# Attention output built transposed, with values and state as weights, and four dense matmuls at the head of each chunk

**Trace summary.** The page is one execution under the profiler, slowest core; times in us unless marked ns, Lnnn a source line. Parts: engine busy times, 40 slices in busy tenths (PEclk is TensorE's granted clock), DMA queues, the critical chain, the costliest instruction groups (busy, mean ns, idle before and its releaser), DMA issues.

```text
span 1083.0 us, 14722 instructions
## 1 busy us (share of the span) xinstructions
PE 1044.5 (96%) x5237; PEld 872.1 (81%) x5237; DVE 538.0 (50%) x770; ACT 464.2 (43%) x777; POOL 133.2 (12%) x146
## 2 busy tenths in 40 slices
PE   5999999899999999999999999999999999999997
PEld 4999898778887788877888778888888888888885
DVE  8576879366666766667777732222222222222221
ACT  2222222177777877778777722221321222322212
POOL 2221212230000000002445530000000000000000
PEclk9999967699999999999999999999999999999999
DMA  5343434110000000000111110000100000100001
GB/s 163 93 120 100 145 109 124 52 51 1 1 1 1 1 0 0 0 0 17 50 51 44 51 30 1 1 1 1 59 0 0 0 0 0 58 1 1 1 1 59
DMA packets 35339, 37.55 MB, mean 35 GB/s; under 512 B 4064, under 2 KB 26080, under 8 KB 35296
## 3 DMA queue, kind: packets, MB, share of 16 engines
q1 hardware_dynamic: 35296, 36.98, 11.4%
HBM read 32.24 MB, written 4.72 MB: 34 GB/s over the span
## 4 chain that ended last, share of the span: by engine, by line
PE 91%; DVE 4%; ACT 2%; issue 2%; DMA 0%; DVEq 0%; SPq 0%; ACTq 0%
PE banks L851 26%; PE banks L853 25%; PE banks L852 25%; PE banks L784 5%; PE banks L766 3%; PE banks L791 3%; PE banks L801 1%; PE banks L771 1%; PE banks L810 1%; DVE suffix L572 1%; DVE prefix L589 1%; DVE xlo L724 0%; DVE glo L716 0%; DVE probs L606 0%; ACT sets L468 0%
## 5 line engine op out<-in xcount | busy, mean ns | idle before, releaser
L851 PE MATMUL banks<-xhi,whi 128*128 (+1 forms) x720 | 286.4, 398 | 4.1 <-DVE xlo L724 2.6
L853 PE MATMUL banks<-xhi,wlo 128*128 (+1 forms) x720 | 284.2, 395 | 0.0
L852 PE MATMUL banks<-xlo,whi 128*128 (+1 forms) x720 | 282.1, 392 | 0.0
L851 PE MATMUL banks<-ghi,whi 128*128 128x512 f32 x504 | 200.0, 397 | 7.5 <-DVE glo L716 7.2
L853 PE MATMUL banks<-ghi,wlo 128*128 128x512 f32 x504 | 198.2, 393 | 0.0
L852 PE MATMUL banks<-glo,whi 128*128 128x512 f32 x504 | 196.8, 390 | 0.0
L744 DVE TENSOR_TENSOR prod<-prod,banks 128x512 f32<-128x512 f32 x72 | 49.5, 688 | 291.9 <-PE banks L853 291.9
L851 PEld LDWEIGHTS banks<-xhi,whi 128*128 128x128 f32 x720 | 136.2, 189 | 34.0 <-DVE xlo L724 3.0
L853 PEld LDWEIGHTS banks<-xhi,wlo 128*128 128x128 f32 x720 | 136.1, 189 | 32.6
L852 PEld LDWEIGHTS banks<-xlo,whi 128*128 128x128 f32 x720 | 136.4, 189 | 31.1
L517 ACT ACTIVATE prod<-banks 128x512 f32<-128x512 f32 x72 | 43.2, 600 | 189.5 <-PE banks L853 189.5
(11 more groups left out here) (66 smaller groups left out, 998.5 us busy)
## 6 DMA issues: line engine op xcount, KB each, us to landing
raw<-w_out_dram SPq DMA_DIRECT2D x28, 192.0 KB, 2.4
xb<-f_dram SPq DMA_DIRECT2D x48, 96.0 KB, 2.4
kb<-k_dram SPq DMA_DIRECT2D x48, 96.0 KB, 2.2
qb<-q_dram SPq DMA_DIRECT2D x48, 96.0 KB, 2.2
vb<-v_dram SPq DMA_DIRECT2D x24, 192.0 KB, 2.4
out_dram<-rows_out SPq DMA_DIRECT2D x18, 256.0 KB, 2.2
raw<-w_in_dram SPq DMA_DIRECT2D x16, 192.0 KB, 2.8
raw<-w_gate_dram SPq DMA_DIRECT2D x12, 192.0 KB, 2.4
```

Of the source, the lines that this page charges most:

```text
L851: pe.matmul(ps, hi, xh, start=first, stop=False)
L852: pe.matmul(ps, hi, xl, start=False, stop=False)
L853: return pe.matmul(ps, lo, xh, start=False, stop=last)
```

**Old kernel.**

- median of 3 runs: 1093.53 us (1081.23 to 1107.25)
- profiled execution, its span: 1085.04 us, 1083.0 us
- busy: TensorE, VectorE, ScalarE, GpSimd: 96%, 50%, 43%, 12% of the span
- first matmul of the first MLP: 212.54 us
- MLP matmul (512 columns) in the chain, at 213.33 us and at 233.18 us: 0.43 us, 0.23 us
- granted clock, 200 to 220 us and 240 to 260 us: 0.57, 1.00

**Computes.**

```python
# batch 4, 8 heads, sequence 768, head_dim 48
f = 1 / (1 + exp(-f_logit))
for t in range(S):
    state = f[:, :, t, :, None] * state + k[:, :, t] (x) v[:, :, t]
    y[:, :, t] = q[:, :, t] @ state
x = y as 3072 tokens x 384
h = x @ w_in;  x = (h * tanh(softplus(h))) @ w_out          # d_ff 2048
out = (sigmoid(x @ w_gate) * (x @ w_val)) @ w_out2          # d_ff 1536
```

**Modification.** The output of a chunk is now built with its features on the partitions: values and state are the weights, the masked scores and q are the moving operand, 128 columns wide. The values come from memory with the two heads of a pair 96 columns apart and zeros between them, the state is copied into a tile of that form by ScalarE (`widen`). The fourth pair is spread over partitions 96 to 127 of the three output pieces, and the rows of `w_in` are permuted on the host to match. `y_rows` and `features` go away, and x is split right out of PSUM. The state is carried in PSUM: the decayed state is put in by an identity matmul and the new sums are added to it, so that VectorE's `carry` goes away. Ahead of each chunk from step 4 to step 23 TensorE does four fp32r matmuls of 384 columns into a bank that nobody reads (`keep_clock`). The path for unsafe gates is adapted; it does not run with these inputs.

```diff
             def values(b, n):
                 g = b * NCH + n
-                wait(pe, ysb_done, g)
+                x, v = x_ps[n % 2], vb[:, n % 3]
+                wait(pe, xlo_done, g - 1)
                 pe.wait_ge(probs_done, g + 1)
...
-                for a in range(PAIRS):
-                    for par in range(2):
-                        hd = 2 * a + par
-                        mm = pe.matmul(y_ps[:, par, a * D:(a + 1) * D], probs[:, n % 2, par * PAIRS + a, :], vb[:, n % 3, hd * D:(hd + 1) * D],
-                                       start=a == 0, stop=n == 0 and a == PAIRS - 1, skip_group_check=True)
+                for par in range(2):
+                    last_a = PAIRS - 1
+                    rest = probs[:, n % 2, par * PAIRS + last_a, :]
+                    for c in range(KC):
+                        mm = pe.matmul(x[0:2 * D, c, :], v[:, c, par * D:(par + 2) * D], probs[:, n % 2, par * PAIRS + c, :],
+                                       start=par == 0 and c == 0, stop=par == 1 and n == 0, skip_group_check=True)
+                        if par <= c <= par + 1:
+                            mm = pe.matmul(x[2 * D:P, c, :], v[:, last_a, par * D + 32 * c:par * D + 32 * c + 32], rest,
+                                           start=par == 0 and c == 0, stop=(par == 1 or c == 0) and n == 0, skip_group_check=True)
                 if n > 0:
-                    pe.wait_ge(decay_done, b * (NCH - 1) + n)
-                    for a in range(PAIRS):
-                        for par in range(2):
-                            hd, rows = 2 * a + par, slice(par * HALF, par * HALF + D)
-                            mm = pe.matmul(y_ps[:, par, a * D:(a + 1) * D], qb[rows, n % NCH, a, :], state[rows, a, :],
-                                           start=False, stop=a == PAIRS - 1, skip_group_check=True)
+                    pe.wait_ge(wide_done, 2 * (b * (NCH - 1) + n))
+                    for c in range(KC):
+                        pe.matmul(x[0:2 * D, c, :], wide[:, c, :], qb[:, n % NCH, c, :], start=False, stop=True, skip_group_check=True)
+                        mm = pe.matmul(x[2 * D:P, c, :], wide[:, PAIRS - 1, 32 * c:32 * c + 32], qb[:, n % NCH, PAIRS - 1, :],
+                                       start=False, stop=True, skip_group_check=True)
                 mm.then_inc(y_done, 1)
                 if n == NCH - 1:
                     return
+                wait(pe, decay_done, b * (NCH - 1) + n)
+                if n > 0:
+                    pe.matmul(ds_ps, ident[:, :], state[:, :, :], start=True, stop=False, skip_group_check=True)
                 pe.wait_ge(ktsb_done, b * (NCH - 1) + n + 1)
-                wait(pe, state_done, b * (NCH - 1) + n)
...
-            def features(b, n):
...
+            def keep_clock():
+                for c in range(KC):
+                    pe.matmul(idle_ps, whi[:, 0, c * P:(c + 1) * P], whi[:, 0, :], start=True, stop=True)
+                pe.matmul(idle_ps, wlo[:, 0, 0:P], whi[:, 0, :], start=True, stop=True)

             def attention(b, n):
...
-                for lag, do in ((1, scores), (3, features), (2, values)):
+                if not isinstance(b, int) or B * NCH > b * NCH + n >= 4:
+                    if isinstance(b, int) and (b, n) == (0, 4):
+                        pe.wait_ge(w_ready, 1)
+                    keep_clock()
+                for lag, do in ((1, scores), (2, values)):
...
+            def widen(b, n):                                   # ScalarE
+                if n == 0:
+                    return
+                g = b * NCH + n
+                act.wait_ge(decay_done, b * (NCH - 1) + n)
+                act.wait_ge(y_done, g)
+                for par in range(2):
+                    rows = slice(par * HALF, (par + 1) * HALF)
+                    act.activation(wide[rows, :, par * D:(par + 1) * D], state[rows, :, :], ACT.Copy).then_inc(wide_done, 1)
...
             def attention(b, n):                               # ScalarE
-                for lag, do in ((0, gates), (1, keep_total), (4, x_high), (2, k_rows), (3, y_rows)):
+                for lag, do in ((0, gates), (2, widen), (3, x_high), (0, keep_total), (2, k_rows)):
...
             def decay(b, n):                                   # VectorE
...
-                dve.wait_ge(state_done, b * (NCH - 1) + n)
-                dve.tensor_tensor(state[:, :, :], state[:, :, :], total(g).unsqueeze(2).to_broadcast([P, PAIRS, D]), ALU.mult).then_inc(decay_done, 1)
+                dve.wait_ge(ds_done, b * (NCH - 1) + n)
+                wait(dve, wide_done, 2 * (b * (NCH - 1) + n - 1))
+                dve.tensor_tensor(state[:, :, :], ds_ps, total(g).unsqueeze(2).to_broadcast([P, PAIRS, D]), ALU.mult).then_inc(decay_done, 1)
...
-                for lag, do in ((0, suffixes), (3, carry), (2, decay), (4, x_low), (0, k_decayed), (0, prefixes), (0, q_decayed), (1, mask)):
+                for lag, do in ((2, decay), (0, suffixes), (0, k_decayed), (3, x_low), (0, prefixes), (0, q_decayed), (1, mask)):
```

More of the change, by code:

```diff
@@ L47 @@
 LOOK = 2
+VW = 3 * D
 T_SAFE = 1e-12
-ZEROED = 12
+ZEROED = 13
 ROOT, Y_SHIFT, Z_SHIFT, MISH_K = 0.2798491220034162, 1.200595289745728, 0.8158012363459893, 0.6035533808434461
@@ L117, in attention_mlp_mlp @@
         kb = sb("kb", [P, 3, PAIRS, C], F32, at)
-        vb = sb("vb", [P, 3, DM], F32, at)
+        vb = sb("vb", [P, 3, PAIRS, VW], F32, at)
         prefix = sb("prefix", [P, PAIRS, C + 1], F32, at)
@@ L124, in attention_mlp_mlp @@
         last = sb("last", [P, PAIRS, C + 1], F32, at)
-        y_sb = sb("y_sb", [P, DM], F32, at)
+        wide = sb("wide", [P, PAIRS, 2 * D], F32, at)
         ident = sb("ident", [P, P], F32, at)
@@ L142, in attention_mlp_mlp @@
         vcast = probs[:, 0, PAIRS:H, :]
+        y_sb = probs[:, 1, 0:KC, :]
         at = [shared]
@@ L159, in attention_mlp_mlp @@
         s_ps = banks[:, 0:2, :].rearrange("p b (h t) -> p (b h) t", h=PAIRS)
-        y_ps = banks[:, 2:4, 0:PAIRS * D]
-        sums_ps = bank[2][:, 0:DM].rearrange("p (h a e) -> p h a e", h=2, a=PAIRS)
+        x_ps = [bank[2 + i][:, 0:DM].rearrange("p (c t) -> p c t", c=KC) for i in range(2)]
+        sums_ps = bank[6][:, 0:DM].rearrange("p (a h e) -> p h a e", h=2, a=PAIRS)
         ds_ps = bank[4][:, 0:PAIRS * D].rearrange("p (a e) -> p a e", a=PAIRS)
         kt_ps = bank[5][:, :].rearrange("p (a e) -> p a e", a=PAIRS)
-        yt_ps = bank[6][:, 0:DM].rearrange("p (c t) -> p c t", c=KC)
         h_ps = bank[6:8]
@@ L168, in attention_mlp_mlp @@
         guard_ps = bank[7][0:1, 0:P]
+        idle_ps = bank[7][:, 0:DM]
         vrow_ps = bank[0][:, :].rearrange("p (a t) -> p a t", a=PAIRS)
@@ L184, in attention_mlp_mlp @@
         kt_done, ktsb_done = sem("kt_done"), sem("ktsb_done")
-        y_done, ysb_done, ds_done = sem("y_done"), sem("ysb_done"), sem("ds_done")
-        decay_done, state_done = sem("decay_done"), sem("state_done")
-        yt_done, xhi_done, xlo_done = sem("yt_done"), sem("xhi_done"), sem("xlo_done")
+        y_done, ds_done = sem("y_done"), sem("ds_done")
+        decay_done, wide_done = sem("decay_done"), sem("wide_done")
+        xhi_done, xlo_done = sem("xhi_done"), sem("xlo_done")
         col_min_done, guard_t_done, min_done, guard_done = sem("col_min_done"), sem("guard_t_done"), sem("min_done"), sem("guard_done")
@@ L418, in k_rows, with x_high @@
                 act.activation(kt_sb[:, n % 2], kt_ps, ACT.Copy).then_inc(ktsb_done, 1)
-            def y_rows(b, n):
+            def widen(b, n):
[7 more added lines that the diff above has]
+                    act.activation(wide[rows, :, par * D:(par + 1) * D], state[rows, :, :], ACT.Copy).then_inc(wide_done, 1)
+            def x_high(b, n):
                 g = b * NCH + n
                 act.wait_ge(y_done, g + 1)
[L423 to L429, removed]
+                act.activation(xhi[:, :, bass.ds(g * C, C)], x_ps[n % 2], ACT.Copy).then_inc(xhi_done, 1)
             def attention(b, n):
-                for lag, do in ((0, gates), (1, keep_total), (4, x_high), (2, k_rows), (3, y_rows)):
+                for lag, do in ((0, gates), (2, widen), (3, x_high), (0, keep_total), (2, k_rows)):
                     if at := lag_a(b, n, lag):
@@ L436, in _ @@
             act.wait_ge(zeroed, ZEROED)
-            run_a(act, 5, 4, attention)
+            run_a(act, 4, 3, attention)
             def redo_chunks(b):
@@ L448, in redo_chunks @@
                         act.wait_ge(kv_done, s + 1)
-                        act.activation(vcast.rearrange("p a (h r) -> p (a h) r", h=2),
-                                       vb[:, 0].rearrange("p (h e) -> p h e", h=H)[:, :, bass.ds(e, 1)].to_broadcast([P, H, HALF]),
-                                       ACT.Copy).then_inc(vcast_done, 1)
+                        for par in range(2):
+                            act.activation(vcast[:, :, par * HALF:(par + 1) * HALF],
```

(62 more changed lines are left out.)

**Forecast.** Attention, ending at 212.5 of 1083 us, was taken as the bound. Four chunks to about 50 us, twenty at 6.5 to 180, 10 of tail: near 190; MLP gives back about 5: about 1056, so 1060 by the median, range 1042 to 1082.

**Effect.** The kernel now needs 2.1% more time.

The changed kernel took 1098.83 us, the median of 10 runs (1097.32 to 1104.06). Ten runs of the kernel before had a median of 1088.23 us (1067.07 to 1107.25, and one of 2501.95). The ratio is 1.021, with a 95% interval of 1.0152 to 1.0268: the kernel got slower, where 1060 us had been forecast; whether by more than 2% is not settled. This ratio, like those further down, goes by the fast runs of either kernel, those within 1.5% of its fastest, so it is not the quotient of the medians.

What follows compares the result with a forecast made beforehand.

Steps and rivals of the forecast that it cites:

- the size of a record: Attention chunk's output: 20 value and 12 state records at 0.107 us each, estimated 2.1 and 1.3 us at the upper clock.
- The only doubt it had about the widths: Attention output: the new value and state records bring no gain by themselves, unless the 96-wide and 32-wide pieces overlap.
- The pace that VectorE was to set: Attention: with the clock up, a chunk wants about 6 to 7 us of TensorE, close to VectorE's 6.2.
- The clock: Attention: the denser stream and the four dense matmuls keep TensorE's clock up, where it was mostly at the lower level.
- The strongest way to slower: Attention: clock stays low, wider records and added matmuls cost 13 us a chunk instead of 9.9; some 1150 us.
- The start of the first MLP: First MLP matmuls, 0.43 us each instead of 0.23 behind a cool attention, give back about 5 us.
- the forecast's 60 us: Attention outside the twenty chunks: the first four chunks to about 50 us and 10 us of tail.
- the last 4 us of the forecast: Whole kernel: about 1056 us raised to 1060 because the median before lies above its profile.

**Why the prediction was wrong.**

**The main cause.** The change writes each output piece as a 96-wide and a 32-wide matmul in turn, and in this kernel, at the upper clock level, TensorE loses about 0.145 us each time the width of the weights goes between 96 or more and 32. A chunk had 14 such changes. With the same matmuls merely ordered by width, 2 are left, and the kernel took 1061.24 us instead of 1098.83: 37.6 us, with the attention over at 192.7 us instead of 230.4. In the chain of one chunk, values, state and identity matmul fell from 5.86 us (3.17, 2.17, 0.52) to 4.12 (2.30, 1.49, 0.33); 1.74 us over 12 changes is 0.145 us each. By the weight loads, what is lost is overlap: within one width the next load starts up to 0.27 us before the matmul ahead of it ends, at a change only 0.07 to 0.08 us before. The Trainium skill, TensorEngine Tiling (Array Packing), Key Properties, says "Changing tiling mode (not just tile) drains the TensorE", without a price. The trace agrees that a change costs: three 32-wide state matmuls behind others of their width take 0.66 us, 0.22 each, and a 32-wide one behind a 96-wide one 0.34. That the two widths are two such modes, and that the lost overlap is this draining, is a reading that no run here shows.

**The step that failed: the size of a record.** The forecast put a chunk at 6.5 us; it took 8.9 on average over a batch row. It priced the new output at 0.107 us a record, the pace of the old value records at the upper clock level, so 2.1 us for the values and 1.3 for the state. Grouped by width the records do take about that: 1.31 us over 12 is 0.109, 0.99 over 8 is 0.124. As the change orders them they took 3.17 and 2.17 us, 0.17 on average. The forecast counted the records and read the price off a run of records of one shape; it never asked what stands next to each. The only doubt it had about the widths was that the two might overlap, a gain.

**The pace that VectorE was to set.** The forecast had TensorE at 6 to 7 us a chunk, close to VectorE's 6.2 us, which was to be the floor. In the chunk looked at, TensorE's pieces came to 9.1 us (0.90 dense, 1.09 scores, 0.66 key transposes, 5.86 above, 0.62 sums), and 0.9 us of waiting for ScalarE's key copy came on top, 10.0 us from the end of one chunk's sums to the next; this is a new wait that the forecast did not see: `widen` stands ahead of that copy on ScalarE and itself waits for the decay. Moving the copy to the front took the 13.4 us of waiting away and 13.5 us of time with it (15.4 us of the attention in the profiled execution). VectorE was busy for 11.6 to 14.7 us of 20.

**The clock: right.** In the changed kernel the granted clock reads 1.00, the upper level, in every window from 40 to 220 us, and the same 16 score records take 1.09 us, 2.01 at the lower level in the kernel before. The forecast named the denser stream and the four dense matmuls together as what would hold it. That also stands: without the dense matmuls the clock fell to 0.76 to 0.83 in stretches and the kernel took 1115.73 us; the dense matmuls alone in the old kernel held 1.00 only to some point between 100 and 120 us and then gave 0.50, with no gain that could be told (1080.24 to 1109.43 us, where the old kernel beside it had 1067.63 to 1098.88). What the clock gave, the alternating widths and the wait took: 9.88 us for a chunk at the upper level, where the old kernel has 9.87 at the lower. And the old kernel was not at the lower level throughout: its first batch row, whose 16 value records take 3.28 us in every chunk, took 55.7 us, but its third 43.4, with a granted clock of 0.69 to 0.82 in the windows of 20 us from 120 to 180 us. The changed kernel took 53.5 us for that row, so it lost where the old one had the upper level already.

**The strongest way to slower: wrong mechanism.** It was to come from a clock that stays low. It came with the clock up, from what stands between the records.

**The start of the first MLP: not reached.** The forecast gave 5 us back because the MLP would start at the upper level. After the change its first matmuls still took 0.43 us each, with a granted clock of 0.66 from 230 to 235 us; only with the widths grouped did the second one take 0.23. From the end of the attention on, the changed kernel takes 870.9 us, the old one 870.6, and the one grouped by width 868.1: 2.5 us back, not 5.

That the kernel grouped by width took 1061.24 us, where 1060 had been forecast for the change as it is, is in part luck. A chunk takes 7.3 us there and not 6.5, with the wait for ScalarE, 13.4 us in all, still in it; the start and the tail of the attention take less than the forecast's 60 us (192.7 less twenty chunks of 7.3 leaves about 46); the MLP gives back half of what was forecast; and the last 4 us of the forecast were added for a median above its profile, which at 1061.24 and 1062.55 us this kernel does not have.

**What to carry to other kernels.**

Price a matmul by its neighbours as well as by its shape: where pieces of different widths share an accumulator, issue all of one width and then all of the other, and read the cost of a change off a place where a lone record stands beside a run of its kind. A faster clock gives nothing that the new instructions do not leave standing; divide the period into pieces and check that they sum to it before calling another engine the floor. And when an engine gets a new in-order task that waits for late data, look at what stood behind that place in its queue.

**What the runs showed of the hardware that was not expected.**

- Between 96-wide and 128-wide weights no cost of a change is seen: a 96-wide pair behind 128-wide transposes takes 0.22 us, and the 128-wide identity matmul takes 0.33 us behind 96-wide ones, but 0.52 behind a 32-wide one. Going from 64-wide to 128-wide costs as well: three dense matmuls take 0.72 us behind the key-value sums and 0.54 behind 96-wide ones.
- At the lower clock level a change costs more: without the dense matmuls, in a stretch where the granted clock was 0.50, a 96-wide pair behind a 32-wide one took 0.67 us and a 32-wide pair 0.57, where a 96-wide pair behind 128-wide transposes took 0.43: about 0.24 us more for the 96-wide pair, against 0.17 (0.39 less 0.22) at the upper level.
- A granted clock of 1.00 can stand in a stretch in which nothing was recorded yet. In the kernel before the first clock record of the trace begins at about 122 us, and the windows from 20 to 120 us read 1.00, while 16 value records take 3.28 us there, just as from 140 to 150 us, where the windows read 0.50. The Trainium skill, TensorE: Matmul & The Clock Gate, Seeing it yourself, says of these clock records that they have been seen to be unreliable. The durations of a record that is there in every chunk are the better witness.
